# Windowed attention followed by four experts: normalising the exponents on VectorE before they are transposed

**Trace summary.** How to read it: one execution, slowest core, us unless ns; L and a number is a source line. 1 busy time by engine, 2 the same in 40 slices (tenths; PEclk the granted TensorE clock), 3 DMA queues, 4 the chain that set the end, 5 groups by cost and what they waited for, 6 DMA issues and landing times.

```text
span 921.7 us, 14295 instructions
## 1 busy us (share of the span) xinstructions
PE 894.9 (97%) x5032; PEld 802.1 (87%) x5032; DVE 521.8 (57%) x1285; ACT 370.1 (40%) x998; POOL 178.4 (19%) x187
## 2 busy tenths in 40 slices
PE   6788999999999999999999999999999999999998
PEld 4667989889899898989989889899898898998996
DVE  5987787786543454743626827636368267264331
ACT  5666655555242233613506416224165153251320
POOL 4665733332031400000005220000033200000000
PEclk9878999999999999999999999999999999999999
DMA  6466545451131124132124342321242333303102
GB/s 189 154 196 214 163 133 186 128 180 51 57 109 58 53 82 140 46 115 92 58 82 136 92 152 78 115 92 45 82 137 90 115 128 94 113 1 114 58 30 74
DMA packets 58326, 97.46 MB, mean 106 GB/s; under 512 B 8816, under 2 KB 29456, under 8 KB 58256
## 3 DMA queue, kind: packets, MB, share of 16 engines
q1 hardware_dynamic: 54224, 80.03, 27.2%
q10 hardware_dynamic: 4032, 16.52, 5.7%
HBM read 72.85 MB, written 23.67 MB: 105 GB/s over the span
## 4 chain that ended last, share of the span: by engine, by line
PE 83%; DVE 5%; DMA 5%; POOL 3%; issue 2%; ACT 1%; SPq 1%; DVEq 0%; POOLq 0%
PE bank L1146 31%; PE bank L1128 19%; PE bank L1081 11%; PE bank L1090 11%; PE bank L1063 4%; PE bank L1031 3%; PE bank L1048 3%; DMA stage<-w 3%; POOL wc_lo L569 2%; DMA acc_dram<-acc 1%; PE bank L1071 1%; DVE probs L860 1%; DVE sums_eps L874 1%; ACT w_hi L600 0%; DVE acc L813 0%
## 5 line engine op out<-in xcount | busy, mean ns | idle before, releaser
L1128 PE MATMUL bank<-xc_hi,wc_hi 128*128 128x384 f32 x504 | 170.2, 338 | 2.6 <-ACT snap L633 2.4
L1128 PE MATMUL bank<-xc_hi,wc_lo 128*128 128x384 f32 x504 | 169.3, 336 | 0.0
L1146 PE MATMUL bank<-w_hi,hs_hi 128*128 128x512 f32 x432 | 168.3, 390 | 1.0 <-DVE hs_lo L805 1.0
L1128 PE MATMUL bank<-xc_lo,wc_hi 128*128 128x384 f32 x504 | 169.2, 336 | 0.0
L1146 PE MATMUL bank<-w_hi,hs_lo 128*128 128x512 f32 x432 | 168.4, 390 | 0.0
L1146 PE MATMUL bank<-w_lo,hs_hi 128*128 128x512 f32 x432 | 168.3, 390 | 0.0
L633 ACT ACTIVATE snap<-bank 128x384 f32<-128x384 f32 x108 | 52.9, 489 | 229.3 <-PE bank L1128 229.1
L813 DVE SCALAR_TENSOR_TENSOR acc<-bank,share,acc 128x512 f32<-128x512 f32 x54 | 40.4, 748 | 138.8 <-PE bank L1146 138.8
L569 POOL TENSOR_TENSOR wc_lo<-stage,wc_hi 128x256 fp32r<-128x256 f32 x36 | 28.2, 810 | 433.4 <-DVE w_sums L762 433.4
L1128 PEld LDWEIGHTS bank<-xc_hi,wc_hi 128*128 128x128 f32 x504 | 95.1, 189 | 6.0 <-ACT snap L633 3.9
L805 DVE SCALAR_TENSOR_TENSOR hs_lo<-snap,hs_hi 128x384 fp32r<-128x384 f32 x108 | 63.5, 588 | 60.4 <-ACT hs_hi L643 58.8
(11 more groups left out here) (87 smaller groups left out, 1485.2 us busy)
## 6 DMA issues: line engine op xcount, KB each, us to landing
stage<-w SPq DMA_DIRECT2D x128, 128.0 KB, 2.7
qk_raw<-qk ACTq DMA_DIRECT2D x28, 576.0 KB, 4.2
acc_dram<-acc SPq DMA_DIRECT2D x54, 256.0 KB, 2.0
acc<-acc_dram SPq DMA_DIRECT2D x54, 256.0 KB, 2.9
xs<-x_dram SPq DMA_DIRECT2D x16, 768.0 KB, 5.2
inv_bc<-inv_dram SPq DMA_DIRECT2D x32, 144.0 KB, 3.0
x_dram<-x SPq DMA_DIRECT2D x4, 1152.0 KB, 6.1
out<-acc SPq DMA_DIRECT2D x18, 256.0 KB, 2.0
```

What stands on the lines that cost most here:

```text
L1128: last = pe.matmul(ps[:, 0:GROUP], wt[:, w], xt[:, at], start=first and k == 0 and m == 0, stop=k == HALF_K - 1 and m == 2, skip_group_che ...
L1146: last = pe.matmul(y_later[t % 2][:, :], ht[:, h], wt[:, f * DM:(f + 1) * DM], start=at == 0 and m == 0, stop=at == FT - 1 and m == 2)
```

**Timings so far.**

- median of 3 runs: 916.71 us (916.43 to 918.83)
- profiled execution, its own time: 923.48 us
- span of the profile: 921.7 us
- busy: PE, PEld, DVE, ACT, POOL: 894.9, 802.1, 521.8, 370.1, 178.4 us
- chain that ended last: PE, DVE, DMA, POOL, issue: 83%, 5%, 5%, 3%, 2%

**Reference program.**

```python
batch, n_heads, seq, head_dim = (4, 8, 576, 64)      # _attn_setup
...
scores = scale * np.matmul(q, k.transpose(0, 1, 3, 2))
...
mask = (rel >= 0) & (rel < window)                    # window 128
scores = np.where(mask, scores + bias[None], -1000000000.0)
scores = scores - np.max(scores, axis=-1, keepdims=True)
attn = np.exp(scores)
attn = attn / (np.sum(attn, axis=-1, keepdims=True) + 1e-09)
return np.matmul(attn, v).astype(np.float32)
...
N, D, E, F = (2304, 512, 4, 1024)                     # x is the attention's output, all heads side by side
p = domain_probs / (domain_probs.sum(-1, keepdims=True) + 1e-09)
for e in range(E):
    h = np.maximum(x @ w1[e], 0.0)
    out += p[:, e:e + 1] * (h @ w2[e])
```

**Patch.** DVE takes the reciprocals of head `j-1` early in step `j` and multiplies its exponents with them in SBUF (`scale`), before PE transposes them; outputs are then plain copies, made in the step of their product. The transpose of the reciprocals, their store and their broadcast load are gone, and ACT now copies both halves of the transposed exponents. There are three buffers of exponents in place of two. Heads 0 to 9 use whole q and k (no splitting) on alternating halves of PE's rows; before, that held for heads 0 and 1. Ten steps, not 11, run alone, with the first weights spread over 14 steps instead of 15, and in the ten POOL rounds the weights in place of ACT. v is padded on the host and comes in one transfer. PE multiplies zeros eight times before the first scores. Within a step alone, the product with v comes ahead of the transposes.

```diff
-SLOTS = [(0, 1), (2, 3), (4,)]
+
+
+SLOTS = [(0, 2), (1, 3), (4,)]
+BANK_OF = {u: b for b, units in enumerate(SLOTS) for u in units}
...
-ALONE = HEADS + 3
-STEPS = NHEAD + 3
+ALONE = HEADS + 2
+STEPS = NHEAD + 2
...
-for _j, _n in enumerate([0, 1, 2, 1, 2, 1, 2, 1, 2, 2, 2, 4, 4, 4, 4]):
+for _j, _n in enumerate([0, 1, 2, 1, 2, 1, 2, 2, 2, 2, 4, 4, 4, 5]):
...
-RAW = 2
+RAW = ALONE
 QKBUFS = 3
-
-
-def attention_experts(nc, qk, va, vb, dp, w1, w2, out):
+PBUFS = 3
+
+IDLE = 8
...
-            rows = DH if n < RAW else P
-            eng.dma_start(qk_raw[n % QKBUFS][0:rows, :], qk[n:n + 1, 0:rows, :].rearrange("a d s -> (a d) s"))\
+            eng.dma_start(qk_raw[n % QKBUFS][:, :], qk[n:n + 1, :, :].rearrange("a d s -> (a d) s"))\
                .then_inc(qk_in[n % QKBUFS], 16)
 
...
         def _(sp):
             def load_v(n):
                 need(sp, o_ready[1], n - VBUFS + 1)
-                sp.dma_start(v_raw[n % VBUFS][:, 0:VCOLS - DH], va[n:n + 1, :, :]
-                             .rearrange("a p c -> (a p) c")).then_inc(v_in[n % VBUFS], 16)
-                sp.dma_start(v_raw[n % VBUFS][0:LASTQ, VCOLS - DH:VCOLS], vb[n:n + 1, :, :]
-                             .rearrange("a p c -> (a p) c")).then_inc(v_in[n % VBUFS], 16)
+                sp.dma_start(v_raw[n % VBUFS][:, :], va[n:n + 1, :, :].rearrange("a p c -> (a p) c"))\
+                  .then_inc(v_in[n % VBUFS], 16)
...
-            def store_inv(n):
-
-                slot = n % INV_SLOTS
-                sp.wait_ge(inv_kept, n + 1)
-                sp.dma_start(inv_dram[slot:slot + 1, :].rearrange("a (u p) -> (a u) p", p=P),
-                             inv_t(n)).then_inc(inv_out[slot], 16)
-
-            def load_inv(n):
-
-                slot, half = n % INV_SLOTS, n % 2
-                sp.wait_ge(inv_out[slot], (n // INV_SLOTS + 1) * 16)
-                need(sp, x_done[0], n - 1)
-                need(sp, x_done[1], n - 1)
-                sp.dma_start(inv_bc[half * DH:(half + 1) * DH, :],
-                             inv_dram[slot:slot + 1, 0:SEQ].to_broadcast([DH, SEQ])).then_inc(inv_in[half], 16)
-
...
+            def weights_hi(c):
+                s = c % STAGES
+                _, two, cols = chunk_place(c)
+                pool.wait_ge(zero_set, 1)
+                pool.wait_ge(stage_in[s], (c // STAGES + 1) * 16)
+                pool.tensor_tensor((w2_hi if two else w1_hi)[:, cols], stage[s][:, :],
+                                   zero[:, 0:1].to_broadcast([P, CHUNK]), ALU.add).then_inc(stage_hi[s], 1)
+
...
                 for c in FIRST_CHUNKS.get(j, ()):
+                    if j < ALONE:
+                        weights_hi(c)
                     weights_lo(c)
...
             def transposed(n):
-                act.wait_ge(pt_ready[0], n + 1)
-                need(act, o_ready[1], n)
-                act.activation(pt[:, 0:BANKC], pt_bank[0][:, :], ACT.Copy).then_inc(pt_done[0], 1)
+                for b in range(2):
+                    act.wait_ge(pt_ready[b], n + 1)
+                    need(act, o_ready[1], n)
+                    act.activation(pt[:, b * BANKC:(b + 1) * BANKC], pt_bank[b][:, :], ACT.Copy).then_inc(pt_done[b], 1)
 
...
-                for c in FIRST_CHUNKS.get(j, ()):
+                for c in FIRST_CHUNKS.get(j, ()) if j >= ALONE else ():
...
+            dve.memset(pt[:, 0:P], 0.0).then_inc(idle_set, 1)
...
-                need(dve, inv_turned, n)
-                dve.reciprocal(inv[:, :], sums_eps[:, :]).then_inc(inv_done, 1)
-
-            def keep_inv(n):
-                dve.wait_ge(inv_turned, n + 1)
-                if n >= 2:
-                    dve.wait_ge(inv_out[(n - 2) % INV_SLOTS], ((n - 2) // INV_SLOTS + 1) * 16)
-                if live(n + 2):
-                    dve.wait_ge(scores_ready[2], n + 3)
-                dve.tensor_copy(inv_t(n), o_bank[1][0:UNITS, INV_COL:INV_COL + P]).then_inc(inv_kept, 1)
+                dve.reciprocal(inv[n % 2][:, :], sums_eps[:, :]).then_inc(inv_done, 1)
 
             def outputs(n):
 
                 b, h = divmod(n, HEADS)
-                half = n % 2
-                rows = slice(half * DH, (half + 1) * DH)
-                dve.wait_ge(inv_in[half], (n // 2 + 1) * 16)
-                dve.wait_ge(inv_turned, min(n + 2, NHEAD))
+                x_row = x_kt[n % 2 * DH:(n % 2 + 1) * DH, h // 2, b * SEQ:(b + 1) * SEQ]
+                dve.wait_ge(o_ready[0], n + 1)
+                for turn in range(2):
+                    dst, src = [a.rearrange("d (i t c) -> d i t c", t=2, c=P)[:, :, turn, :]
+                                for a in (x_row[:, 0:BANKC], o_bank[0][turn * DH:(turn + 1) * DH, :])]
+                    last = dve.tensor_copy(dst, src)
+                last.then_inc(x_done[0], 1)
+                dve.wait_ge(o_ready[1], n + 1)
                 if live(n + 3):
                     dve.wait_ge(scores_ready[2], n + 4)
-                x_row = x_kt[rows, h // 2, b * SEQ:(b + 1) * SEQ]
-                dve.wait_ge(o_ready[0], n + 1)
-                for turn in range(2):
-                    dst, src, by = [
-                        a.rearrange("d (i t c) -> d i t c", t=2, c=P)[:, :, turn, :]
-                        for a in (x_row[:, 0:BANKC], o_bank[0][turn * DH:(turn + 1) * DH, :], inv_bc[rows, 0:BANKC])]
-                    last = dve.tensor_tensor(dst, src, by, ALU.mult)
-                last.then_inc(x_done[0], 1)
-                dve.wait_ge(o_ready[1], n + 1)
-                dve.tensor_tensor(x_row[:, BANKC:SEQ], o_bank[1][0:DH, O_COL[1]:O_COL[1] + LASTQ],
-                                  inv_bc[rows, BANKC:SEQ], ALU.mult).then_inc(x_done[1], 1)
-
-            def transposed(n):
-                dve.wait_ge(pt_ready[1], n + 1)
-                need(dve, o_ready[1], n)
-                dve.tensor_copy(pt[:, BANKC:2 * BANKC], pt_bank[1][:, :]).then_inc(pt_done[1], 1)
+                dve.tensor_copy(x_row[:, BANKC:SEQ], o_bank[1][0:DH, O_COL[1]:O_COL[1] + LASTQ])\
+                    .then_inc(x_done[1], 1)
+
+            def scale(n):
+
+                dve.wait_ge(inv_done, n + 1)
+                for u in range(UNITS):
+                    row = probs[n % PBUFS][0:ROWS[u], PCOL[u]:PCOL[u + 1]]
+                    dve.tensor_scalar(row, row, inv[n % 2][0:ROWS[u], u:u + 1], None, ALU.mult).then_inc(scaled[u], 1)
...
-                if live(j - 2):
-                    keep_inv(j - 2)
+                if live(j - 1):
+                    reciprocals(j - 1)
+                    scale(j - 1)
                 if live(j + 2) and j + 2 >= RAW:
                     make_k_hi(j + 2)
                 hook(j - 1, 1, piece)
-                if live(j - 2):
-                    transposed(j - 2)
-                if live(j - 3):
-                    outputs(j - 3)
-                if live(j - 1):
-                    reciprocals(j - 1)
                 hook(j - 1, 2, piece)
                 for r, k in group_tiles(j - 1):
                     group_lo(r, k)
-                if j == 2:
+                if j == 1:
                     make_shares()
                 if live(j + 1):
                     add_bias(j + 1, 0)
                     add_bias(j + 1, 1)
                 hook(j, 0, piece)
+                if live(j - 2):
+                    outputs(j - 2)
...
+            def whole_scores(n, banks):
+                raw = qk_raw[n % QKBUFS]
+                pe.wait_ge(qk_in[n % QKBUFS], (n // QKBUFS + 1) * 16)
+                for b in banks:
+                    need(pe, scores_read[b], n)
+                for u in sorted(chain(*(SLOTS[b] for b in banks))):
+                    b = BANK_OF[u]
+                    at, half = SLOTS[b].index(u) * SPAN, slice(b % 2 * DH, (b % 2 + 1) * DH)
+                    q0, k0, keys = u * P, max(u - 1, 0) * P, COL1[u] - COL0[u]
+                    last = pe.matmul(s_bank(n, b)[0:ROWS[u], at:at + keys], raw[half, q0:q0 + ROWS[u]],
+                                     raw[half, SEQ + k0:SEQ + k0 + keys], start=True, stop=True)
+                    if u == SLOTS[b][-1]:
+                        last.then_inc(scores_ready[b], 1)
+
+            def split_scores(n, b):
                 par = n % 2
-                if n < RAW:
-                    pe.wait_ge(qk_in[n % QKBUFS], (n // QKBUFS + 1) * 16)
-                else:
-                    pe.wait_ge(q_lo_done, n + 1 - RAW)
-                    pe.wait_ge(k_lo_done, n + 1 - RAW)
+                pe.wait_ge(q_lo_done, n + 1 - RAW)
+                pe.wait_ge(k_lo_done, n + 1 - RAW)
                 need(pe, scores_read[b], n)
                 for i, u in enumerate(SLOTS[b]):
-                    k0 = max(u - 1, 0) * P
-                    keys = COL1[u] - COL0[u]
-                    out_s, q0 = s_bank(n, b)[0:ROWS[u], i * SPAN:i * SPAN + keys], u * P
-                    if n < RAW:
-                        raw = qk_raw[n % QKBUFS]
-                        last = pe.matmul(out_s, raw[0:DH, q0:q0 + ROWS[u]], raw[0:DH, SEQ + k0:SEQ + k0 + keys],
```

(179 more changed lines are left out.)

**Forecast.** Full PE sets the end once the first expert joins; before that PE is not the limit and DVE is busier. Joining 17 us earlier, with shared-stage terms cancelling, gives 916.7 - 17 = about 900 us, range 890 to 910.

**Effect.** Change in run time: -0.75%.

The kernel after took 911.32 us (median of 5; 910.05 to 913.27) against 917.91 us of the kernel before, a ratio of 0.9925, 95% interval 0.9897 to 0.9953: 6.6 us faster. Timed again beside each other, 912.96 against 920.81 us, it was 0.9923 (0.9896 to 0.9951).

The account below looks back on a forecast made before the run.

Parts of the forecast that it names:

- two stages: Attention alone, bounded by DVE rather than PE, until 82.22 us; then the first expert joins and a full PE sets the end.
- 17 us: Stage alone: the first expert joins at 65 us instead of 82, one step fewer being part of the gain.
- a first step near 8 us and ten steps of 5.7 us: Stage alone: steps fall from 6.8 to about 5.7 us, the first starts near 8 instead of 14.25 us.
- The terms it priced for VectorE: Per head: 0.68 us of copying exponents and, for heads alone, 0.85 of rounding k go; 1.4 of scalings come.
- less splitting on GpSimd: Stage alone: with less splitting on POOL the pace should fall to about 5.7 us; no separate size given.
- The price of scaling alone: DVE's five new scalings a head: estimated 0.28 us each, 1.4 us a head, with 0.42 each as upper bound.
- The start of the sum: The first expert's matmul joins at 82.22 us in the kernel before; the gain is counted from there.
- these cancel: Stage beside the expert: one more head, at most 4.5 us of PE, against 4.4 us of transposes gone.
- One more head beside the expert: Stage beside the expert: one head more costs at most 4.5 us of PE.
- 22 transposes of reciprocals fewer: Stage beside the expert: 22 transposes go, up to 0.31 us each, say 0.2, so 4.4 us saved.
- TensorE was to stay full: Beside the expert: DVE is busy 16.21 of 20 us, gains 1.4 us a head, loses about 1; PE should stay full.

**Why the prediction was wrong in size.**

The prediction said 900 us (890 to 910) for a measured 911.3: faster, as it had it, by 6.6 us instead of 17. Its account had two stages: attention alone would become 17 us shorter, and the stage with the first expert beside it would keep its length. Of the 10.4 us that are missing, the shared stage took 4.6 by becoming longer, the stretch behind it 3.2, and 2.2 had never been there in the mean of the traces; the last 0.4 is less than the traces differ by.

**The main cause of the gain is a shorter stage alone, and it needs two parts of the change together**: whole q and k, which relieve VectorE and GpSimd, and the end of the reciprocals' trip through DRAM (with the step fewer and what else is in the change). The expert's first matmul moved from 80.0 to 65.2 us (means of four and three traces). With whole q and k undone in the new kernel it stood at 74.61 us, 5.4 us before the old mean. VectorE and GpSimd were nearly full again (19.30 and 17.62 of 20 us), and the kernel took 920.95 us, ratio to before 1.0023, since the shared stage took 176.2 us there against 171.9. With whole q and k given to the old kernel it stood at 76.42 us, 3.6 us before the old mean, and the kernel took 918.46 us, ratio 1.0000. VectorE fell to 15.60 of 20 us, but the chain went over to the store and load of the reciprocals, 48.6% of it from 28 to 76 us. So neither half shows in the kernel's time, and 5.4 + 3.6 us are less than the 14.8 of both. Not all of that difference is shown to be the two limits, for the old kernel with whole q and k had them on one half of TensorE's rows and the new one alternates, which wasn't tried by itself.

The prediction argued from VectorE and GpSimd only, and yet had this stage right: a first step near 8 us and ten steps of 5.7 us, ending at 65, against 7.59 us and 5.5 us a step in the first trace of the new kernel. That is in part luck. The terms it priced for VectorE (0.68 and 0.85 us gone, 1.4 us new) are worth 0.1 us a step, not the 1.1 from 6.8 to 5.7; the rest was put down to less splitting on GpSimd without a sum, and the DRAM trip was not seen.

**The price of scaling alone** was estimated at 0.28 us a unit, 1.4 us a head. From 20 to 45 us the fifteen wide units took 0.348 us each, partly overlapping, and all units kept VectorE busy for 7.5 us in five heads (4.4 + 1.6 + 1.5), 1.5 us a head. That term was right there. Beside the expert, where it was taken to be the same, the scalings were busy 43.0 us for 22 heads, 2.0 us a head.

**The start of the sum was an exception.** The first expert's join at 82 us, from which the 17 us were counted, came from an execution of 923.5 us, while the time predicted from was the 916.7 us median. Four traces join at 78.4 to 82.0 us, mean 80.0. That is 2.2 us of the 17 that the mean of the traces does not have.

**The step that failed most was "these cancel".** One more head beside the expert (at most 4.5 us) and 22 transposes of reciprocals fewer (4.4 us) were to weigh the same, and TensorE was to stay full. The stage grew from 171.9 to 176.5 us, by 4.6, and three readings bear on that:

- One head more costs 2.6 us by the length of the stage: with eleven steps alone in place of ten it took 173.9 us. The clock was lower at the start of that trace (0.50, the level of 1.2 GHz, in the first 2 us), and its first transposes began 8.30 us after the expert's first matmul, against 7.49 and 7.52 in two traces of the new kernel at 0.98 to 1.00; so I estimate 3.4 us. The bound of 4.5 held.
- A transpose of reciprocals was priced at 0.2 us, from its recorded length of up to 0.31. Its true price is the delay of what follows. On TensorE's timeline before, then after, from the product with v to the expert's next matmul:

```profile
91.30 1.10 PE L1048 MATMUL bank<-pt,v_raw 128*64 128x128 f32 x18
92.33 0.27 PE L1071 MATMUL bank<-ident,inv 128*5 128x128 f32 x1
92.36 0.33 PE L1031 MATMUL bank<-k_hi,q_stack 128*64 128x192 f32 x1
...
92.62 0.36 PE L1081 MATMUL bank<-xg_hi,w_hi 128*128 128x384 f32 x1
```

```profile
72.25 1.10 PE L1019 MATMUL bank<-pt,v_raw 128*64 128x128 f32 x18
73.28 0.30 PE L994 MATMUL bank<-k_hi,q_stack 128*64 128x192 f32 x1
...
73.51 0.36 PE L1048 MATMUL bank<-xg_hi,w_hi 128*128 128x384 f32 x1
```

  92.62 - 91.30 = 1.32 us against 73.51 - 72.25 = 1.26: 0.06 us, or 1.3 us for 22 of them, not 4.4. The other steps that still make scores repeat it, in two traces of each kernel: 1.31 or 1.32 us before, 1.26 after. The next matmul starts 0.03 us after the transpose, which overlaps it.
- VectorE is late. It was judged by its average (16.21 of 20 us before), and it has room on average, yet in single steps TensorE waits for scaled exponents and for the expert's rests: it waited 3.1 us in one trace of the new kernel, 2.1 and 2.3 in two others, and 1.1 us, before its transposes, in all four of the old. With scalings of one column the waits were 0.2 us and the stage took 173.2 us, 3.3 less.

2.6 + 3.3 - 1.3 is the 4.6 us by the lengths as they stand. That it closes so exactly is chance: the 2.6 and the 3.3 are from one trace each, two of the four traces before also lost 0.6 to 0.9 us to a lower clock at the start of the stage (without them it grew from 171.5 to 176.5 us), and the old kernel's own waits are in none of the three terms. What the runs show is the order: the head and VectorE's lateness are each worth about 3 us, the transposes about 1.

Where such a wait comes from is seen at 65 us in the first trace of the new kernel. VectorE's scalings of one head with GpSimd idle, then at 65 us, GpSimd's splitting of weights there, and TensorE:

```profile
10.56 1.29 DVE L873 TENSOR_SCALAR probs<-probs,inv 128x128 f32<-128x128 f32 x5
```

```profile
65.01 2.98 DVE L873 TENSOR_SCALAR probs<-probs,inv 128x128 f32<-128x128 f32 x5
...
68.29 1.01 DVE L878 SCALAR_TENSOR_TENSOR h_lo<-bank,h_hi 128x384 fp32r<-128x384 f32 x2
```

```profile
64.68 2.94 POOL L529 TENSOR_TENSOR w_lo<-stage,w_hi 128x256 fp32r<-128x256 f32 x4
```

```profile
68.97 0.41 PE L1048 MATMUL bank<-xg_hi,w_hi 128*128 128x384 f32 x1 [0.63 <-DVE h_lo L878]
```

Five scalings that took 1.29 us with GpSimd idle (at 10.56 us) take 2.98 us while GpSimd runs four operations of its own, and the expert's rest behind them keeps TensorE waiting for 0.63 us. The Trainium skill, page "SBUF — State Buffer", section "Terms", says that VectorE and GpSimd arbitrate for a shared port pair as an exclusive lock held for the whole instruction, and that the loser blocks. The trace agrees with that in direction: 0.348 us a wide unit from 20 to 45 us, where GpSimd was busy 7.91 of 20 us (20 to 40 us), and 0.530 from 45 to 63 us, where it was busy 14.6 of 18. GpSimd's share alone does not set it, for beside the expert a unit took 0.446 us with GpSimd at some 7 of 20. With scalings of one column the rounding of k on VectorE beside the expert rose from 0.445 to 0.769 us, so narrower scalings did not free VectorE of all that delay. No run here took GpSimd's work away to prove it.

**What stays open** is 3.2 us behind the shared stage, where both kernels run the same program: 665.1 to 668.2 us in four traces before, 668.2 to 672.0 in three after. Most of it is waiting: TensorE was idle there for 6.1 to 8.3 us before and 8.6 to 10.5 us after. Single differences are in the landing of weights between experts (a long one lasts 4.2 to 7.3 us on the chain, with either kernel) and, in at least two traces of each kernel, in a granted clock that stood at 0.50 after such a wait: 18.1 us of matmuls then took 19.5 to 20.6. Whether the changed kernel meets these more often, by the other timing of its transfers, or whether these few traces happened to, isn't shown.

The price of the zeros multiplied at first, of GpSimd's rounding of the weights, of the alternating halves and of the third buffer of exponents wasn't tried.

**What to carry to other kernels.**

Before a limit's removal is counted, look for the next chain not far below it: with only one half of the change in place the kernel took 920.95 or 918.46 us, no less than before, and with both 911.3. When such a half gains nothing, look stage by stage, since one of them did gain 5.4 us alone and lost them beside the expert. Price an instruction in a full stage by how much later its successor starts, not by its recorded length, and an engine that has room on average still delays a full one in single steps. Take the start of a sum from several traces where executions spread more than the effect.

**What the runs showed of the hardware.**

The scaling of one column took 0.206 us where 256 columns took 0.348: most of its time is not columns. A round trip through DRAM, 2.5 KB stored and loaded back as a broadcast of 144 KB, lasted 6.7 us where the chain shows both halves (3.39 + 3.32), and 7.3 us another time (2.79 + 4.54). The Trainium skill, page "DMA: Bandwidth & Descriptors", section "Anatomy of one DMA", puts a fixed cost of about 2.0 us on a transfer, in a fit for another issuing path; all four halves here lie above that.

Scores of 64 rows were faster on alternating halves of TensorE's rows. The ten matmuls of one head, all on one half in the old kernel with whole q and k, and then alternating in the new one (there from one PSUM bank to another, too), both at a granted clock of 1.00, the level of 2.4 GHz:

```profile
20.16 4.15 PE L1027 MATMUL bank<-qk_raw 64*128 64x128 f32 x10 [0.66 <-DVE neg_max L860]
```

```profile
36.38 1.60 PE L981 MATMUL bank<-qk_raw 64*128 64x128 f32 x10 [0.60 <-DVE neg_max L834]
```

4.15 us become 1.60, so more than half is saved; this was seen in the traces only and not tried by itself, and the halves are not told apart from the banks.
